# Attention sums with channels on the partitions, and the bonus written as diagonals into the masked scores

**Profile.** One profiled execution on the slowest core, in us unless ns is written; L12 is line 12 of the kernel. 1 busy time (PEld: TensorE's weight loads), 2 busy tenths in 40 slices (PEclk: granted clock), 3 DMA queues, 4 the chain that ended last, 5 costly groups with the idle time before them and its releaser, 6 DMA issues.

```text
span 498.0 us, 8967 instructions
## 1 busy us (share of the span) xinstructions
PE 458.4 (92%) x2739; PEld 397.3 (80%) x2739; DVE 379.2 (76%) x548; ACT 310.8 (62%) x516; POOL 125.1 (25%) x151
## 2 busy tenths in 40 slices
PE   6999999996969999999999992779999999999992
PEld 3899999996548888888888881469888988898882
DVE  7778887865758878888787852588989898989880
ACT  1332213332248888888888840169899989998970
POOL 4000000000032532222223210034444544454440
PEclk8767766775779999999999996979999999999997
DMA  8586988832644110577511003576686786210000
GB/s 296 99 233 209 273 247 247 226 115 64 237 159 143 33 51 25 163 261 252 174 48 32 28 16 86 190 248 217 257 260 211 264 274 224 85 29 33 26 16 4
DMA packets 38498, 75.40 MB, mean 151 GB/s; under 512 B 7076, under 2 KB 26622, under 8 KB 38480
## 3 DMA queue, kind: packets, MB, share of 16 engines
q1 hardware_dynamic: 32832, 65.58, 41.9%
q0 software_dynamic: 4096, 9.55, 5.7%
q10 hardware_dynamic: 1552, 0.05, 0.2%
HBM read 70.02 MB, written 8.31 MB: 157 GB/s over the span
## 4 chain that ended last, share of the span: by engine, by line
PE 76%; DMA 9%; DVE 7%; issue 3%; SPq 1%; ACT 1%; DVEq 0%; ACTq 0%; POOL 0%; POOLq 0%
PE bank L789 18%; PE bank L755 17%; PE bank L794 8%; PE bank L766 8%; PE bank L773 6%; PE bank L671 5%; PE bank L676 3%; DMA xrow<-x_rows,gidx 2%; PE bank L728 2%; DMA wt<-in_w_dram 2%; PE bank L742 2%; DMA w1s<-in_moe_w_dram 2%; PE bank L633 1%; PE bank L658 1%; DMA w2s<-in_moe_w_dram 1%
## 5 line engine op out<-in xcount | busy, mean ns | idle before, releaser
L1108 DVE TENSOR_TENSOR w_parts<-w1s,w_parts 128x1536 fp32r<-128x1536 f32 x60 | 105.4, 1760 | 46.8 <-ACT w_parts L537 46.8
L1116 DVE TENSOR_TENSOR w_parts<-w2s,w_parts 128x768 fp32r<-128x768 f32 x120 | 107.8, 957 | 0.0
L537 ACT ACTIVATE w_parts<-w1s 128x1536 fp32r x60 | 88.7, 1482 | 21.6 <-SPq L327 12.7
L755 PE MATMUL bank<-w_parts,xT_hi 128*128 128x512 f32 x360 | 99.5, 407 | 2.1 <-ACT xT_hi L551 2.1
L789 PE MATMUL bank<-w_parts,hT_hi 128*128 128x384 f32 x480 | 96.1, 341 | 0.6
L544 ACT ACTIVATE w_parts<-w2s 128x768 fp32r x120 | 94.6, 838 | 2.6
L789 PEld LDWEIGHTS bank<-w_parts,hT_hi 128*128 128x128 f32 x480 | 82.4, 188 | 7.3 <-issue 7.3
L755 PEld LDWEIGHTS bank<-w_parts,xT_hi 128*128 128x128 f32 x360 | 68.6, 195 | 15.3 <-issue 1.8
L402 POOL COPY gidx<-tok 128x1 int32 (+1 forms) x34 | 20.0, 590 | 205.5 <-DVE tok L1098 147.2
L766 PE MATMUL bank<-w_parts,xT_lo 128*128 128x512 f32 x180 | 53.5, 406 | 0.0
L794 PE MATMUL bank<-w_parts,hT_lo 128*128 128x384 f32 x240 | 51.2, 334 | 0.0
(11 more groups left out here) (135 smaller groups left out, 538.6 us busy)
## 6 DMA issues: line engine op xcount, KB each, us to landing
w1s<-in_moe_w_dram SPq DMA_DIRECT2D x16, 1536.0 KB, 6.7
w2s<-in_moe_w_dram SPq DMA_DIRECT2D x16, 1536.0 KB, 7.3
rkt<-in_rk_dram SPq DMA_DIRECT2D x12, 288.0 KB
vt<-in_v_dram SPq DMA_DIRECT2D x8, 336.0 KB, 3.7
vT<-in_vT_dram SPq DMA_DIRECT2D x8, 288.0 KB, 10.0
x_rows<-out_pair SPq DMA_DIRECT2D x4, 576.0 KB, 4.4
wt<-in_w_dram SPq DMA_DIRECT2D x12, 146.4 KB
rkt<-in_rk_dram SPq DMA_DIRECT2D x2, 768.0 KB
```

Of the source, the lines that this page charges most:

```text
L537: nc.scalar.activation(w1c[:, HI, :, cols], w1s[:, bass.ds(s, 1), :, cols].rearrange("p a k n -> p (a k) n"), ACT.Copy).then_inc(w1_hi[m], 1)
L755: nc.tensor.matmul(h_ps[f][:], xT[HI][:, q, :], w1c[:, z, q, cols], start=(q == 0 and z == HI), stop=False)
L1108: nc.vector.tensor_tensor(w1c[:, LO, :, cols], w1s[:, bass.ds(s, 1), :, cols].rearrange("p a k n -> p (a k) n"), w1c[:, HI, :, cols].bitca ...
L1116: nc.vector.tensor_tensor(w2c[:, LO, ks, :].rearrange("p k n -> p (k n)"), w2s[:, bass.ds(s, 1), ks, :].rearrange("p a k n -> p (a k n)"), ...
```

**Starting point.**

| what | value |
|---|---|
| time, median of 3 runs | 505.73 us (501.78 to 506.4) |
| profiled execution: its own time | 500.48 us |
| profiled execution: span of the profile | 498.0 us |
| granted TensorE clock, mean | 0.892 |
| TensorE busy | 458.4 us (92%) |
| VectorE busy | 379.2 us (76%) |
| ScalarE busy | 310.8 us (62%) |
| moved by DMA | 75.40 MB |

**Reference program.**

```python
# B, H, S, D = 2, 8, 768, 48
for t in range(S):
    cur = np.einsum('bhd,bhe->bhde', u[None] * kt, vt)            # the bonus: r.(u k) times v
    y[:, :, t] = np.einsum('bhd,bhde->bhe', rt, state + cur)
    state = wt[:, :, :, None] * state + np.einsum('bhd,bhe->bhde', kt, vt)
...
x = y.transpose(0, 2, 1, 3).reshape(B * S, H * D)                 # 1536 rows of 384
logits = x @ w_gate + modality_bias[modality_id]                  # 8 experts, one for each row
out = gate_w * (np.maximum(x @ w1[e], 0.0) @ w2[e])               # w1 384x1024, w2 1024x384
...                                                               # a second such layer, with a capacity
```

**Modification.** The sums are made with the channels on the partitions: v (64 columns with padding) and the states are the weights, A and Q stream. A second set of matmuls, with these sums as weights, turns them to rows and multiplies them by the gate in the same pass; ScalarE evacuates both. The bonus is no longer added behind: ScalarE writes it as diagonal matrices into A, and VectorE copies the scores above the diagonal over them with a predicate. The bonus matmul streams 64 columns (its 2 columns repeated 32 times) and is made for the next group. VectorE's product of r and k comes first in its group. The tiles vT and Cv are gone; the state is one scan over 48 columns instead of two over 56. Loads of w and r, k are one transfer each, the decay rows are padded to a multiple of 64 elements, and the weights of experts 0 and 1 come in quarters over 8 groups, with expert 2's behind the last store.

```diff
-                    yy = yy_ps[f][:, 0:CF * 2 * DV].rearrange("t (c n) -> t c n", c=CF)
                     for c in range(CF):
                         for hh in range(2):
-                            nc.tensor.matmul(yy[:, c, hh * DV:(hh + 1) * DV], A[:, f, hh, c, :],
-                                             vt[g % 2][:, CF * f + c, hh, :], start=(c == 0 and hh == 0), stop=False)
+                            half = slice(HALF * hh, HALF * hh + HALF)
+                            nc.tensor.matmul(yy_ps[f][half, c * P:(c + 1) * P], vt[g % 2][:, CF * f + c, hh, :],
+                                             A[:, f, hh, c, :], start=(c == 0), stop=False)
                     pe.wait_ge(state_ready, g + 1)
-                    for c in range(CF * f, CF * f + CF):
-                        if c:
-                            ins = nc.tensor.matmul(yy[:, c - CF * f, :], Q[g % 2][:, c, :],
-                                                   states[:, :, :, c].rearrange("d h e -> d (h e)"),
-                                                   start=False, stop=(c % CF == CF - 1))
-                    ins.then_inc(yy_filled, 1)
+                    for c in range(CF):
+                        for hh in range(2):
+                            chans = slice(HALF * hh, HALF * hh + D)
+                            if CF * f + c:
+                                ins = nc.tensor.matmul(yy_ps[f][chans, c * P:(c + 1) * P], states[chans, :, CF * f + c],
+                                                       Q[g % 2][chans, CF * f + c, :], start=False, stop=(c == CF - 1))
+                    ins.then_inc(sums_filled, 1)
+            def rows_of(g):
+                for f in range(2):
+                    pe.wait_ge(sums_evac, 2 * g + f + 1)
+                    for c in range(CF):
+                        ins = nc.tensor.matmul(yy_ps[f][:, c * DG:(c + 1) * DG], sums[f][:, c * P:(c + 1) * P],
+                                               rows_gate[:, g % GB, :], start=True, stop=True)
+                    ins.then_inc(rows_filled, 1)
...
+                    ins = nc.tensor.matmul(bank[4][:, CC + UW * c:CC + UW * (c + 1)].rearrange("t (r h) -> t r h", h=2),
+                                           rk[g % 2][:, c, :],
+                                           usel[:, g % GB, :].unsqueeze(1).to_broadcast([P, UR, 2]), start=True, stop=True)
...
             for g in range(NG):
                 key_rows(g)
                 scores(g)
                 increments(g)
-                small_columns(g + 1)
-                outputs(g)
+                if g:
+                    rows_of(g - 1)
+                if g + 1 < NG:
+                    bonus(g + 1)
+                sums_of(g)
+            rows_of(NG - 1)
...
+                        ins = nc.scalar.activation(A[:, f, hh, c, :], ident[:], ACT.Copy,
+                                                   scale=C[:, CF * f + c, hh:hh + 1])
...
+                nc.scalar.activation(sums[f][:], yy_ps[f][:, 0:CF * P], ACT.Copy).then_inc(sums_evac, 1)
...
+                nc.scalar.activation(out_pair[i % 2][:, chunks, g % 2, :], rows[:, :, 0:HD], ACT.Copy)
+                nc.scalar.activation(lg_part[:, b, chunks, :, q], rows[:, :, HD:DG], ACT.Copy).then_inc(rows_evac, 1)
...
             for g in range(NG):
+                diagonals(g, 0)
                 key_rows(g)
-                small_columns(g + 1)
-                bonus(g)
+                diagonals(g, 1)
+                if g:
+                    sums_out(g - 1, 1)
+                    rows_out(g - 1, 0)
+                    rows_out(g - 1, 1)
                 if g + 1 < NG:
+                    bonus_columns(g + 1)
                     spread_decay(g + 1)
+                sums_out(g, 0)
...
-                    ins = nc.vector.tensor_tensor(A[:, f, hh], sc_ps[f][hh][:, 0:CF * P].rearrange("s (c t) -> s c t", c=CF),
-                                                  causal[:].unsqueeze(1).to_broadcast([P, CF, P]), ALU.mult)
+                    ins = nc.vector.copy_predicated(A[:, f, hh], earlier[:].unsqueeze(1).to_broadcast([P, CF, P]),
+                                                    sc_ps[f][hh][:, 0:CF * P].rearrange("s (c t) -> s c t", c=CF))
...
             for g in range(NG):
                 more = g + 1 < NG
                 if more:
+                    products(g + 1)
                     at = half_scans(g + 1)
                 mask(g, 0)
                 if more:
                     at = inverses(g + 1, at)
                 mask(g, 1)
+                state(g)
                 if more:
                     other_scans(g + 1, at)
-                state(g)
-                if more:
                     keys(g + 1)
                     queries(g + 1)
-                outputs(g, 0)
-                if more:
-                    products(g + 1)
-                outputs(g, 1)
```

More of the change, by code:

```diff
@@ L31, in rwkv_moe_moe @@
     HD = 2 * D
-    DV = D + E
+    DG = HD + E
     NT = N // P
@@ L44, in rwkv_moe_moe @@
     CF = 3
+    WROW = wseg.shape[2]
+    UR = 32
     assert S % P == 0 and CH == 2 * CF and E % NSLOT == 0 and D <= HALF
@@ L60, in rwkv_moe_moe @@
         nw_ps = bank[7]
-        small_ps = bank[4]
         lg_ps = bank[7]
-        KT4, CC, VW = DV * CH, 0, 2 * CH
-        assert KT4 + P <= 512 and VW + 2 * E * CH <= 512
+        KT4, CC, UW = D * CH, 0, 2 * UR
+        assert KT4 + P <= 512 and CC + UW * CH <= 512 and 8 * UR <= 512 and CF * DG <= CF * P
         rk_ps, tab_ps = bank[6], bank[5]
@@ L73, in rwkv_moe_moe @@
         usel = sb("usel", [P, GB, 2])
-        lg_part = sb("lg_part", [P, B, CH, E, 2 * GB + 1])
+        lg_part = sb("lg_part", [P, B, CH, E, GB + 1])
         ident = sb("ident", [P, P])
         before = sb("before", [P, P], BF16)
-        causal = sb("causal", [P, P])
+        earlier = sb("earlier", [P, P], I32)
         ones = sb("ones", [P, P], BF16)
@@ L87, in rwkv_moe_moe @@
         slot_no = sb("slot_no", [P, P])
-        wg_g = sb("wg_g", [HD, GB, 2 * E])
+        rows_gate = sb("rows_gate", [P, GB, DG])
         wg_k = sb("wg_k", [P, KD, E])
@@ L131, in att @@
                 return attention.enter_context(nc.sbuf_tensor(name, shape, F32))
-            wt = [att(f"wt{p}", [P, NSEG * SEG + 1]) for p in range(2)]
+            wt = [att(f"wt{p}", [P, WROW]) for p in range(2)]
             rkt = [att(f"rkt{p}", [P, 2, S]) for p in range(2)]
-            vt = [att(f"vt{p}", [P, CH, 2, DV]) for p in range(2)]
-            vT = [att(f"vT{p}", [HD, S]) for p in range(2)]
+            vt = [att(f"vt{p}", [P, CH, 2, HALF]) for p in range(2)]
             pre = att("pre", [P, NSEG * SEG + 2])
@@ L144, in rwkv_moe_moe @@
             step_decay = att("step_decay", [P, CH - 1])
-            decay = att("decay", [P, DV, CH])
+            decay = att("decay", [P, D, CH])
             KT = att("KT", [P, CH - 1, P])
-            states = att("states", [P, 2, DV, CH])
+            states = att("states", [P, D, CH])
             C = att("C", [P, CH, 2])
-            Cv = att("Cv", [P, CH, 2, DV])
+            sums = [att(f"sums{f}", [P, CF * P]) for f in range(2)]
             out_pair = [att(f"out_pair{z}", [P, CH, 2, HD]) for z in range(2)]
@@ L164, in rwkv_moe_moe @@
         v_loaded = [sem(f"v_in{p}") for p in range(2)]
-        vT_loaded = [sem(f"vT_in{p}") for p in range(2)]
         const_loaded = sem("const_loaded")
         gate_loaded = sem("gate_loaded")
+        gate2_loaded = sem("gate2_loaded")
         ident_set = sem("ident_set")
@@ L170, in rwkv_moe_moe @@
         zeros_set = sem("zeros_set")
+        earlier_set = sem("earlier_set")
+        picks_set = sem("picks_set")
         consts_set = sem("consts_set")
@@ L183, in rwkv_moe_moe @@
         state_ready = sem("state_ready")
-        small_filled = sem("small_filled")
+        bonus_filled = sem("bonus_filled")
         c_evac = sem("c_evac")
[L186 to L189, removed]
+        diag_set = sem("diag_set")
+        sums_filled = sem("sums_filled")
+        sums_evac = sem("sums_evac")
+        rows_filled = sem("rows_filled")
+        rows_evac = sem("rows_evac")
         x_stored = sem("x_stored")
@@ L202, in rwkv_moe_moe @@
         w_loaded = [sem(f"w_loaded{s}") for s in range(NSLOT)]
-        w_first = sem("w_first")
+        w_first = [sem(f"w_first{n}") for n in range(NSLOT - 1)]
         experts_in = sem("experts_in")
@@ L259, in _ @@
         def _(sp):
-            halves = [slice(HALF * hh, HALF * hh + D) for hh in range(2)]
             def load_w(g):
-                for rows in halves:
-                    sp.dma_start(wt[g % 2][rows, :], wseg[g, rows, :]).then_inc(w_loaded_in[g % 2], 16)
+                sp.dma_start(wt[g % 2][:, :], wseg[g]).then_inc(w_loaded_in[g % 2], 16)
             def load_rk(g):
-                for rows in halves:
-                    sp.dma_start(rkt[g % 2][rows, :, :], rk_in[g, rows, :, :]).then_inc(rk_loaded[g % 2], 16)
```

(167 more changed lines are left out.)

21 lines of the change are left out of this document (13 added, 8 removed).

**Effect.** Change in run time: -7.4%.

The changed kernel takes 468.93 us (median of 4 runs, 465.04 to 474.15) against 506.06 us; the ratio is 0.9258, 95% interval 0.9182 to 0.9333. The profiled execution has a span of 468.0 us instead of 498.0. All of it is won in the attention: VectorE's first reduction of the logits begins at 91.53 us instead of 122.42. From the end of the second row gather to the end of the kernel it is 346.7 us (468.0 - 121.3) against 347.3 (498.0 - 150.6).

A forecast was written before the change was run, and what follows sets the result against it. It took a loop between VectorE and TensorE to bound the attention stage. Eight groups of about 11.2 instead of 13.3 us give back 17 us, net 12 after what is returned: 505.7 becomes about 493.5 us, likeliest range 486 to 501.

The forecast's parts named there:

- the size of the new group: Attention groups: about 11.2 us each instead of 13.3 on average, eight of them giving back 17 us.
- VectorE's wait as half of the bound: Attention loop of VectorE and TensorE: VectorE waits 1.80 us for the last output matmuls; the change removes this wait.
- VectorE's load: VectorE in an attention group: about 9.7 us left of 11.00, without output adds and with one state scan of 0.75 us.
- ScalarE's forecast: ScalarE in an attention group: takes over diagonals and evacuations, some 7 us, which fits inside a group.
- What would be returned: Behind the last group: sums, row matmuls and copies in series, about 2.5 us; start and contention together 2 to 3 us.
- The contention: Loads of two experts' weights instead of one: the first row gather, 4.27 us, may take the second's 6.82 us.
- The way to the slower side: Attention: TensorE stays at the lower clock, over 14 us a group, ScalarE adds waits; kernel 509 us, chance of slower 0.07.

**Why the prediction was wrong.**

**The main cause.** Most of the gain is TensorE's clock. In the six middle attention groups it was granted 0.61 to 0.77 of 2.4 GHz before, that is a mix of its two levels, 1.2 and 2.4 GHz, and 0.89 to 1.00 after. These groups fell from 13.58 to 9.72 us on average, 23 of the 30 us between the two profiles. Runs show the cause from both sides: with the change's repeated bonus columns left out, two groups of identical instructions took 16.0 us at 0.50 and 8.9 us at 1.00, and the kernel 484.67 us instead of 468.93; with nothing but wider streams in two matmuls of the old kernel, its clock rose to 0.87 in two groups of 11.8 and 11.9 us, and it took 493.8 us, a ratio of 0.9686 to the kernel before.

The clock is not the whole gain. VectorE has about 11.0 us of work in an old group, so at any clock old groups take at least that on average; TensorE's part of it at the upper level is about 10.4 us by estimate (10.9 us were measured at 1.00 in a run with matmuls of zeros added, less 0.47 us for these). So of the 3.9 us saved in a group the clock alone can account for at most about 2.5 (13.58 to 11.0), two thirds, by estimate. The rest, 1.3 us or more, needs the lighter work: 8.5 us of VectorE and 8.9 us of TensorE. That shows only where the clock is up, for at 0.50 the new group took 16.0 us, more than any old one. What holds the clock up is shown in part: the repeated columns do, and two groups stayed at 1.00 without them. The other parts of the change, such as fewer and larger loads, were not undone one by one.

**The step that failed: the size of the new group.** The prediction gave it 11.2 us, between its 9.5 to 11 us for TensorE at the full clock and 12 us at 0.8. It saw that the old group was partly clock, but it had no term for a clock that rises with the change and carried a mixed clock into the new group. Measured were 9.72 us on average: at the upper level TensorE took 8.9 us, and the clock was there in most groups. The work was over-sized as well, by 0.6 to 2.1 us at the full clock: the four pieces of the sums measured 3.06 us, the row matmuls 1.63 and the bonus 1.31. Two smaller slips did not matter: the old groups were 13.4 us on average and not 13.3 (107.3 us for eight), and what follows the second row gather, mostly the experts' blocks, is 70% of the span and not three quarters (347.3 of 498.0 us).

**VectorE's wait as half of the bound: in the main a symptom.** The prediction had VectorE and TensorE in a loop and VectorE's wait for the last outputs as part of the price. The wait did go (18.9 us in all before), but with a wait for the sums put back ahead of each group the kernel took 466.29 us, no slower than the change. In the old kernel with wider streams, and with its old order, the wait fell to 11.3 us in all and to 0.24 us at the end of a group at 0.87. The outputs are in time when TensorE is at the upper level. The change also makes the state earlier in VectorE's order, which gives the sums more time; what that is worth by itself is not shown.

**VectorE's load: right in kind.** It was forecast at 9.7 us a group instead of 11; 8.5 us were measured on average in the six middle groups, and the single state scan at 0.75 us as forecast. With the row copies put back on VectorE the kernel took 474.52 us, 5.6 us more by the medians, though the intervals overlap by half, and VectorE was busy for 9.66 us of a 9.80 us group. ScalarE's forecast of 7 us a group was right (6 to 7.6).

**What would be returned: half wrong.** The forecast took 2.5 us for the row pass behind the last group (the last sums, the matmuls that turn them to rows, and their copies, in series) and 2 to 3 us for start and contention of loads. The row pass is there, but VectorE does work in that time that it did behind the outputs before. The timeline of VectorE after the last state shows it:

```profile
86.93 0.33 DVE L1002 TENSOR_TENSOR lg_part<-is_mod,mbias 128x96 f32<-128x96 f32 x1
...
88.17 0.15 DVE L1006 CAST cap_f<-cap_i 128x1 f32<-128x1 int32 x1
91.53 0.84 DVE L1013 TENSOR_REDUCE lg<-lg_part 128x48 f32<-128x240 f32 x2 [3.20 <-ACT lg_part L514]
```

The modality's bias is made by 88.3 us, while the sums still run, and from the last sum to the first reduction it is 2.2 us (89.36 to 91.53), where it was 2.3 from the last output matmul before (120.08 to 122.42). The first group's transposes began 2.65 us earlier (11.06 instead of 13.71) and not later. The contention came as forecast: the first gather took 6.98 us instead of 4.27, and from the first reduction to the end of the second gather it was 29.8 us instead of 28.2.

**The way to the slower side** was in the prediction TensorE at the lower level with over 14 us a group. It was the right thing to fear: without the repeated columns just such groups, 15.2 and 16.0 us, appeared. With them only the first group (11.0 to 23.2 us of the profile, at 0.58) was mostly at that level.

**What to carry to other kernels.**

Before a stage is sized, split its rows by granted clock: the same line at two durations in one group (here 1.42 and 2.68 us) says that the engine's rate is a term of its own, and that a change of shape can win or lose more by it than by the work it removes. A second engine's wait for such a stage may only be the slow engine seen from outside; putting the wait back into the faster kernel is a cheap test. Take the other engine's busy time as the floor for what the clock alone can give: here 11.0 us of VectorE in an old group. Then look at what runs beside a new serial step before charging for it.

**What was not expected of the hardware.**

TensorE fell to the lower level while the profile shows no idle time: in the two old groups at 0.61 it was busy for 14.90 of 14.90 us. What it did before the fall in one of them were weight loads with narrow streams, the bonus (2 columns, L653 of the kernel before) and the gate matmuls (16 columns, L658), which took 2.32 us where they took 1.49 in other groups:

```profile
30.02 1.50 PE L653 MATMUL bank<-usel,rk 128*128 128x2 f32 x12
31.38 2.32 PE L658 MATMUL bank<-wg_g,vT 96*128 96x16 f32 x12
33.53 2.79 PE L671 MATMUL bank<-vt,A 128*128 128x56 f32 x12
```

In the old groups at 0.76 the first half of A still ran at the upper level and the second took 2.65 us; in these TensorE had waited 0.3 to 0.5 us for the state just before. In the changed kernel without the copied columns it stayed at 0.50 through a group with 16.00 of 16.00 us busy. The Trainium skill (TensorE: Matmul & The Clock Gate, section "HAM oscillation — how this bites in real kernels") puts the fall down to gaps in which TensorE idles; the rows of the groups at 0.61 do not agree, and the measurement decides. The same page of the Trainium skill (section "What's actually happening") knows two states, 1.2 and 2.4 GHz; with that the trace agrees: 2.68 against 1.42 us for the same six matmuls, and 16.0 against 8.9 us for the same group.

Zero matmuls as a filler did not hold the clock in the old kernel (2.71 us for the A matmuls behind 3 of them in one half of a group, 1.48 in the other, and a whole group of 18.70 us at 0.50), while copied columns in a matmul that was there anyway cost no time that shows: six bonus matmuls took 1.31 us with 64 columns in the changed kernel's chain, beside 1.43 us with 2 columns in the old one's.

What holds a new group up now is data: VectorE waited 5.0 us in all for the loads of r and k, which landed 8.9 and 8.1 us after their issue in two groups; with TensorE and VectorE both near 9 us a group, these are the groups of 11.0 and 10.1 us.
